# Reordering waits around the gate/value phase of an attention and two-MLP kernel: first output product ahead of the last gate/value product

### What is the reference?

```python
# q, k, v: (4, 8, 576, 64); 2304 tokens, model width 512
attn = softmax(where(0 <= i - j < 128, q @ k.T / 8 - slope * |i - j|, -1e9)) @ v
x = attn.reshape(2304, 512)

h = x @ w_in                                   # 512 -> 1024
solu = h * softmax(h)
ln = (solu - mean(solu)) / sqrt(var(solu) + 1e-6) * g_ln
x = ln @ w_out                                 # 1024 -> 512

g, val = x @ w_gate, x @ w_val                 # 512 -> 1536
result = (g * sigmoid(g) * val) @ w_out2       # 1536 -> 512
```

### Which lines change?

At the end of the gate/value phase, the first half of the first output group is issued ahead of the last gate/value product, and the other half behind it. In the step after the last tile, the copy `keep_p16(0)` is made before the normalisation, and the second transpose of the last tile goes into bank 6 and ahead of the matmuls of `layer1_out`; the banks of those drain steps swap places. On VectorE, for the third block of x the splits of the first two slots come earlier within period 4; in the last period the splits of lots 1 and 2 come before the gate and value sums; in the output phase `val_b` comes first in its group, before the splits of the lots two groups ahead.

```diff
--- before.py
+++ after.py
@@ -242,9 +242,13 @@
 
             return xt[part][:, odd, :, :], ps_x.rearrange("p (c n) -> p c n", c=CM)
 
+        def ln_bank(t, h):
+
+            return banks[:, 6, :] if is_at(t, TILES - 1) and h else ps_ln
+
         def x2_bank(f, spare):
 
-            return ps_x[:, 0:256] if spare and f % 2 else ps_x2[:, 0:256]
+            return ps_x[:, 0:256] if spare and f % 2 == 0 else ps_x2[:, 0:256]
 
         def win_lo(n):
 
@@ -567,13 +571,16 @@
 
             def transpose_ln(t, h, odd):
                 pe.wait_ge(ln_ready, t + 1)
-                wait(pe, lnt_done, 2 * t + h)
+                if is_at(t, TILES - 1) and h:
+                    pe.wait_ge(solu_done, TILES)
+                else:
+                    wait(pe, lnt_done, 2 * t + h)
                 for c in range(4):
                     at = (4 * h + c) * P
-                    last = nc.tensor.transpose(ps_ln[:, c * P:(c + 1) * P], solu[:, odd, at:at + P], ident)
+                    last = nc.tensor.transpose(ln_bank(t, h)[:, c * P:(c + 1) * P], solu[:, odd, at:at + P], ident)
                 last.then_inc(lnt_ready, 1)
 
-            def layer1_out(gx, f, chunks, spare, first=False):
+            def layer1_out(gx, f, chunks, spare):
 
                 ps = x2_bank(f, spare)
                 if chunks[0] == 0:
@@ -581,7 +588,7 @@
                     if is_at(gx, 0) and f == 0:
                         pe.wait_ge(wout_done, A_PIECES - CM)
 
-                    wait(pe, x2_copied, 4 * gx + f - (spare and not first))
+                    wait(pe, x2_copied, 4 * gx + f - spare)
                 for c in chunks:
                     for n, (l, r) in enumerate(PASSES):
                         last = mm(ps, wout1[l][:, c, f * P:(f + 1) * P],
@@ -660,7 +667,7 @@
                     qk_scores(t + 1, 0)
                 if cur:
                     attend(t, odd)
-                layer1_out(gx, f, range(0, 8), spare, is_at(t, TILES))
+                layer1_out(gx, f, range(0, 8), spare)
                 if att:
                     qk_scores(t + 1, 1)
                 if cur:
@@ -672,8 +679,10 @@
                     period(0)
                 if prev:
                     transpose_ln(t - 1, 0, 1 - odd)
+                if is_at(t, TILES):
+                    transpose_ln(t - 1, 1, 1 - odd)
                 layer1_out(gx, f + 1, range(0, 6), spare)
-                if prev:
+                if prev and not is_at(t, TILES):
                     transpose_ln(t - 1, 1, 1 - odd)
                 if att:
                     transpose_probs(t + 1, 1)
@@ -724,7 +733,6 @@
                 if n == 1:
                     pe.wait_ge(solu_done, TILES)
                 period(n)
-            product_3(LAST)
 
             def out_product(g, p):
 
@@ -761,7 +769,10 @@
                                   skip_group_check=not start)
                 last.then_inc(op_ready(g)[0], 1)
 
-            for g in range(OPS):
+            out_product(0, 0)
+            product_3(LAST)
+            out_product(0, 1)
+            for g in range(1, OPS):
                 for p in range(2):
                     out_product(g, p)
 
@@ -822,7 +833,7 @@
                 act_e.wait_ge(lnt_ready, 2 * t + h + 1)
                 wait(act_e, x2_ready, 4 * gl - 4)
                 copy(lnt[0][:, gl % 2, 4 * h:4 * h + 4, odd * P:(odd + 1) * P],
-                     ps_ln.rearrange("p (c n) -> p c n", c=4)).then_inc(lnt_hi, 1)
+                     ln_bank(t, h).rearrange("p (c n) -> p c n", c=4)).then_inc(lnt_hi, 1)
 
             def copy_x2(gx, f, spare):
                 act_e.wait_ge(x2_ready, 4 * gx + f + 1)
@@ -914,8 +925,8 @@
                 if is_at(t, TILES):
                     keep_p1(0)
                     keep_p7(0)
+                    keep_p16(0)
                     normalise(t - 1, 1 - odd)
-                    keep_p16(0)
                     for lot in (1, 2):
                         w_hi_part(1, lot)
                 if is_at(t, TILES + 1):
@@ -1139,7 +1150,7 @@
             def ln_lo(t, h, odd, gl):
                 dve.wait_ge(lnt_hi, 2 * t + h + 1)
                 at = (slice(None), gl % 2, slice(4 * h, 4 * h + 4), slice(odd * P, (odd + 1) * P))
-                nc.vector.tensor_tensor(lnt[1][at], ps_ln.rearrange("p (c n) -> p c n", c=4), lnt[0][at],
+                nc.vector.tensor_tensor(lnt[1][at], ln_bank(t, h).rearrange("p (c n) -> p c n", c=4), lnt[0][at],
                                         ALU.subtract).then_inc(lnt_done, 1)
 
             def piece(n):
@@ -1320,20 +1331,21 @@
                     w2_lo_part()
                 if n != 5:
                     st_a(n - 1)
+                if n == 4:
+                    xs_lo_part(2, X_ORDER[2][0])
+                if n == LAST:
+                    lot_lo_part(1)
+                    lot_lo_part(2)
                 gate_b(n)
                 gate_a(n)
-                if n == 4:
-                    xs_lo_part(2, X_ORDER[2][0])
                 if n == 5:
                     xs_lo_part(2, X_ORDER[2][6])
-                if n == LAST:
-                    lot_lo_part(1)
+                if n == 4:
+                    xs_lo_part(2, X_ORDER[2][1])
                 val_b(n)
                 if n == 4:
-                    for slot in X_ORDER[2][1:6]:
+                    for slot in X_ORDER[2][2:6]:
                         xs_lo_part(2, slot)
-                if n == LAST:
-                    lot_lo_part(2)
                 silu(n)
                 st_b(n)
                 if n == 4:
@@ -1347,12 +1359,15 @@
                 lot_lo_part(k)
 
             for g in range(OPS):
+                if g % 7 == 5:
+                    for p in range(2):
+                        val_b(LAST + 1 + 2 * (g // 7) + p)
                 if g < 5:
                     wo_lo_part(g + 2)
                 if g + 2 < OPS:
                     for k in range(LOTS):
                         lot_lo_part(LOTS * (g + 2) + k)
-                part = {3: gate_b, 4: gate_a, 5: val_b}.get(g % 7)
+                part = {3: gate_b, 4: gate_a}.get(g % 7)
                 if part:
                     for p in range(2):
                         part(LAST + 1 + 2 * (g // 7) + p)
```

### Where does the old version spend its time?

How to read it: one execution, slowest core, us unless ns; L and a number is a source line. 1 busy time by engine, 2 the same in 40 slices (tenths; PEclk the granted TensorE clock), 3 DMA queues, 4 the chain that set the end, 5 groups by cost and what they waited for, 6 DMA issues and landing times.

```text
span 737.0 us, 13246 instructions
## 1 busy us (share of the span) xinstructions
PE 716.8 (97%) x4744; PEld 686.0 (93%) x4744; DVE 478.4 (65%) x850; ACT 416.0 (56%) x847; POOL 380.8 (52%) x398
## 2 busy tenths in 40 slices
PE   6999999999999999999999999999999999899998
PEld 5778999999999999889999999999999989799998
DVE  2887777777777677656775655555555699645451
ACT  5897677777777776464634433344443486355340
POOL 3567444454444455773929957769576906200000
PEclk9999999999999999999999999999999999999999
DMA  8623354333343323034223342414326763885822
GB/s 327 258 88 127 115 185 144 129 121 121 119 144 121 114 72 114 29 101 143 76 105 133 115 139 104 143 66 151 118 105 237 273 242 126 327 302 184 263 99 86
DMA packets 49340, 109.92 MB, mean 149 GB/s; under 512 B 3984, under 2 KB 30352, under 8 KB 49296
## 3 DMA queue, kind: packets, MB, share of 16 engines
q1 hardware_dynamic: 49296, 109.33, 42.9%
HBM read 75.11 MB, written 34.21 MB: 148 GB/s over the span
## 4 chain that ended last, share of the span: by engine, by line
PE 89%; DVE 4%; POOL 2%; DMA 2%; issue 1%; ACT 1%; SPq 0%; DVEq 0%; POOLq 0%
PE banks L601 34%; PE banks L759 15%; PE banks L587 14%; PE banks L563 13%; PE banks L549 4%; PE banks L535 2%; PE banks L573 2%; PE banks L526 2%; PE banks L527 2%; PE banks L513 2%; POOL st_sums L1483 1%; DMA lot_raw<-unit_scratch 1%; DMA unit_scratch<-st_sums 1%; DVE xs_lo L1156 1%; DMA early<-in_first 1%
## 5 line engine op out<-in xcount | busy, mean ns | idle before, releaser
L601 PE MATMUL banks<-xs_hi,w_hi 128*128 128x384 f32 x504 | 168.9, 335 | 3.3 <-DVE v_sum L1194 1.5
L601 PE MATMUL banks<-xs_hi,w_lo 128*128 128x384 f32 x504 | 168.4, 334 | 0.0
L601 PE MATMUL banks<-xs_lo,w_hi 128*128 128x384 f32 x504 | 168.4, 334 | 0.0
L601 PEld LDWEIGHTS banks<-xs_hi,w_hi 128*128 128x128 f32 x504 | 94.6, 188 | 4.8 <-DVE v_sum L1194 1.8
L601 PEld LDWEIGHTS banks<-xs_lo,w_hi 128*128 128x128 f32 x504 | 94.6, 188 | 0.0
L601 PEld LDWEIGHTS banks<-xs_hi,w_lo 128*128 128x128 f32 x504 | 94.6, 188 | 0.0
L759 PE MATMUL banks<-lot_hi,wo_hi 128*128 128x384 f32 x252 | 85.0, 337 | 3.5 <-DVE v_sum L1194 3.5
L587 PE MATMUL banks<-lnt_hi,wout_hi 128*128 (+1 forms) x288 | 85.8, 298 | 1.3 <-DVE lnt_lo L1142 0.7
L759 PE MATMUL banks<-lot_hi,wo_lo 128*128 128x384 f32 x252 | 84.9, 337 | 0.0
L759 PE MATMUL banks<-lot_lo,wo_hi 128*128 128x384 f32 x252 | 84.8, 337 | 0.0
L1179 DVE TENSOR_TENSOR lot_lo<-lot_raw,lot_hi 128x768 fp32r<-128x768 f32 x63 | 60.1, 1005 | 37.3 <-ACT lot_hi L772 37.3
(11 more groups left out here) (99 smaller groups left out, 1752.1 us busy)
## 6 DMA issues: line engine op xcount, KB each, us to landing
lot_raw<-unit_scratch SPq DMA_DIRECT2D x63, 384.0 KB, 4.5
qk_raw<-in_qk SPq DMA_DIRECT2D x28, 768.0 KB, 4.2
unit_scratch<-st_sums SPq DMA_DIRECT2D x18, 576.0 KB, 4.4
unit_scratch<-st_even SPq DMA_DIRECT2D x18, 384.0 KB, 2.5
unit_scratch<-st_odd SPq DMA_DIRECT2D x18, 384.0 KB, 3.2
w_raw<-in_wb SPq DMA_DIRECT2D x12, 512.0 KB, 4.7
v<-in_v SPq DMA_DIRECT2D x18, 256.0 KB, 2.6
x_scratch<-x_out SPq DMA_DIRECT2D x18, 256.0 KB, 2.7
```

The source lines that it names most:

```text
L601: last = mm(ps[n % 2], w_of[l][:, k * P:(k + 1) * P], x_of[r][:, k * HALF:(k + 1) * HALF], start=start and k == 0 and i == 0, stop=k == 1 ...
```

### How long did it take before?

| | before |
|---|---|
| median of 3 runs | 735.63 us (734.66 to 737.03) |
| profiled execution, its own time | 738.75 us |
| span of that execution | 737.0 us |
| TensorE (PE) busy | 716.8 us, 97% |
| VectorE (DVE) busy | 478.4 us, 65% |
| ScalarE (ACT) busy | 416.0 us, 56% |
| GpSimd (POOL) busy | 380.8 us, 52% |
| gate/value matmuls (L601), three passes | 168.9 + 168.4 + 168.4 us busy |
| output matmuls (L759), three passes | 85.0 + 84.9 + 84.8 us busy |
| mean granted TensorE clock | 0.998 |

### Faster or slower?

Run time went down by 0.59%.

The changed kernel takes 732.78 us (median of 7, 731.45 to 733.90), the kernel before, timed beside it, 737.03 us (median of 7, 734.66 to 740.00): ratio 0.9941, 95% interval 0.9919 to 0.9964. It is faster by 4.3 us, where 9.1 us were forecast. The two profiled executions differ by 5.6 us: 731.4 us of span against 737.0, and 733.14 us of own time against 738.75.

The account below looks back on a forecast made before the run. TensorE, busy 97% of the span, was taken to bound the kernel; 1.7 + 1.3 + 0.9 + 5.2 = 9.1 us off 735.6 gave 726.5 us, range 724.0 to 731.0; faster 0.93, same 0.04, slower 0.03.

Parts of the forecast that it names:

- Bound by TensorE, so only its waits count: Whole kernel: TensorE is busy 97% of the span, the arithmetic is the same, so only its few waits can be gained.
- Start of the gate/value phase, 1.7 us: TensorE's waits of 0.80 us for ScalarE's copy and 0.70 us at the second transpose go; with refill 1.7 us.
- First product on the third block of x, 1.3 us: TensorE's waits of 0.67 and 0.36 us for splits go, as these move before additions; with refill 1.3 us.
- end of the phase, 0.9 us: Gate/value phase end: the 1.49 us value-sum wait gives way to about 0.8 us for a bank; 0.9 us net.
- Output phase, 5.2 us: The 3.48 us wait for a value sum behind three splits goes, and 1.6 us of low clock; with refill 5.2 us.
- The time that the sum was taken from, 735.6 us: Whole kernel: the starting time from which the summed gain of 9.1 us was taken, giving 726.5 us.
- The low clock, 1.6 us, should not occur: After the output-phase wait, eleven matmuls start 0.32 us apart, not 0.17, costing 1.6 us; without idle time this should not occur.
- The rival, that VectorE's standing for each fifth product would make the splits late in all three blocks: Output phase: 3.6 us of wait and 1.6 us of low clock in each block of columns, 742 us; slower 0.03.

### Why was the prediction right in direction and wrong in size?

The main cause of the small gain: the change takes the waits away that it was seen to take away, but some 3.3 us come back as one new wait of TensorE, 2.20 us for ScalarE's copy of a bank into `out_a`, with nine matmuls at the low clock behind it. With only that copy moved ahead of ScalarE's splits for group 8, the changed kernel takes 729.6 us, 0.9894 of the kernel before in place of 0.9941. The forecast of 726.5 us was too low by 6.3 us; this wait is 3.2 of them (732.8 less 729.6), and the other 3.1 come from the start of the sum: the gain was taken off 735.6 us, and its waits had been read in an execution of 738.75 us.

Point by point:

- **Bound by TensorE, so only its waits count: right.** In every kernel the time followed TensorE's waits; the arithmetic stayed the same.
- **Start of the gate/value phase, 1.7 us: right, a little small.** The copy made ahead of the normalisation, and the second transpose in a bank of its own, took both waits, of 0.80 and 0.70 us, out. The first matmul of the long run of gate/value products starts at 335.95 us and not 338.19; 0.2 us of that was there already in the tile loop.
- **First product on the third block of x, 1.3 us, and end of the phase, 0.9 us: right.** The two waits of 0.67 and 0.36 us are gone. At the end of the phase a wait of 1.49 us became one of 0.66, where 0.8 was forecast, for the reason forecast (a bank that VectorE frees late). All parts up to here bring TensorE to the end of output group 1 at 606.04 us and not 610.22 (the release of GpSimd's sum); 3.9 us were forecast, 4.2 measured, with the 0.2 us of the tile loop in it.
- **Output phase, 5.2 us: this is the step that failed.** The value sum was moved ahead of VectorE's splits of the reloaded blocks. The prediction said that it would be ready at once and that the splits had 6.2 us for 3.7 us of work. Both held, and no wait for VectorE came back in the output groups behind the first. But the term was taken as if nothing else were due at that place, and it was added to the other terms. In the changed kernel it is worth about 1.4 us (5.6 us in all in the traces, less 4.2). Put into the kernel before alone, the same part removed every wait of the output phase: 733.3 us, 3.9 us less by the ratio and 5.5 us less by the profiled spans. So the size was right for the traced execution of the kernel before and wrong behind the other parts.
- **The time that the sum was taken from, 735.6 us: this failed too.** The waits and the low clock were read in an execution that took 738.75 us, but the 9.1 us were taken off the median of three other executions. Of 15 executions of the kernel before timed later, those with a mean granted clock of 1.000 take 735.1 to 736.3 us and those with 0.998, as the traced one has, 737.6 to 738.7: an execution of 735.6 us has, by these, no low clock that could be won back. That is 1.6 of the 3.1 us; the rest is spread between executions, whose cause stays open, as no execution of 735.6 us was traced. Taken off 738.75, the sum gives 729.7 us, and the changed kernel with only the copy moved takes 729.6; the spans of the two traces differ by 8.9 us (737.0 and 728.1), where 9.1 were forecast.
- **Why the parts don't add up.** What output group 7 and ScalarE's splits for group 8 need goes through GpSimd's sums, a store to memory and a reload. The sums are released by TensorE, now 4.2 us sooner, yet the first ends 0.9 us after VectorE's run of splits ends, at about 618.6 us in both kernels. That the two runs end together is no fixed time but two effects that cancel: the run is 2.8 us earlier in the changed kernel and three splits (2.69 us) longer, since ScalarE split the blocks for group 5 at 614.0 us and not 618.2, and VectorE no longer has to pause 1.22 us for them. So the first sum took 12.48 us in place of 8.48. With VectorE held until the sums were made, that sum took 3.93 us and ended 0.9 us after VectorE's last split, the reload came ten microseconds sooner, and the kernel took 729.6 us, as with the copy moved. The early parts without the part in the output phase gained nothing: 739.2 us, ratio 1.0027, with the wait in front of group 6 grown from 3.48 to 6.98 us.
- **The low clock, 1.6 us, should not occur: right where no wait is left, wrong for the changed kernel.** Its new wait brought the slow matmuls back in the traced execution, nine in place of eleven; three of its seven executions have a mean granted clock of 0.998. In the three kernels that have no wait in the output phase (the value sum moved alone, VectorE held, the copy moved), it was 0.999 or 1.000 in every execution.
- **The rival, that VectorE's standing for each fifth product would make the splits late in all three blocks: it did not occur.** No wait for a split of a reloaded block is in any list of TensorE's waits.

### What carries over to other kernels?

When several waits of the critical engine are to be removed, do not add up their lengths: bring the engine to the later place at its new time, and go through each operand and each free buffer it needs there, on every engine, with the time at which each comes if its own chain does not move. A copy that frees a bank should not stand in an engine's program behind work on data that is still being loaded. Take the waits and the time that they are subtracted from out of the same execution, or out of executions with the same granted clock. A helper engine in an unbroken run of instructions with both inputs in SBUF may be what holds another: here a stop of 4 us on VectorE, which was far from the limit, was worth as much as the better order on ScalarE. An instruction with an input from a bank in the midst of that run might serve as well, but no run here tries it.

### What did the hardware show that was not expected?

- **GpSimd's instruction did not get in between VectorE's.** Its sum of 128x384 float32 takes 1.0 us alone, and took 12.48 us when it was released 11.6 us before the end of an unbroken run of VectorE splits, 8.48 us when released 7.6 us before it, 3.93 us where the run was stopped 3.0 us after the release. In each of the six traces it ended 0.87 to 0.89 us after the last of these splits. Once GpSimd had got in, VectorE was the slower: three splits took 4.33 or 4.94 us and not 2.69. The Trainium skill, on the page "SBUF — State Buffer", says in its section "Who interferes with whom" that a VectorE instruction with two SBUF inputs contends with a GpSimd instruction that reads SBUF, and in its section "SBUF: two separate sides" that of the two the one that starts first blocks the other for the whole of itself. The traces agree that one is shut out; they show it shut out over some ten instructions in a row and not over one. What lets GpSimd in is the end of that run and not a pause: in three of the traces (the kernel before, the value sum moved alone, VectorE held) VectorE stands still behind its last split, in the other three (the changed kernel, the early parts alone, the copy moved) it goes straight on with an instruction that takes one input from a bank, and the sum ends just as soon.
- **The low clock follows a wait, and not in every execution.** After the waits of 3.48 us (kernel before), 2.20 us (changed kernel) and 6.98 us (early parts alone), eleven, nine and 18 matmuls start 0.32 us apart and not 0.17, that is at 1.2 and not 2.4 GHz. Of the 15 executions of the kernel before that were timed beside the experiments, six have a mean granted clock of 1.000 and take 735.1 to 736.3 us, eight have 0.998 and take 737.6 to 738.7, and one has 0.995 and takes 739.7. The kernels without a wait in the output phase are narrow: 729.4 to 729.9 us with the copy moved or VectorE held, 733.1 to 733.6 us with the value sum moved alone. In the traces, removing the wait of 3.48 us alone gains 5.5 us, and most of the spread goes with it.
